# VectorE takes over the sums of squares, and two mean-square products move one part later

### Which function is being tuned?

```python
def _moe_ref(x, w1, w2, w3, w_out):
    h = np.maximum(np.maximum(x @ w1, x @ w2), x @ w3)
    return (h @ w_out).astype(np.float32)

def _moe2_ref(x, w_gate, w_val, w_out, rms_g):
    rms = np.sqrt(np.mean(x * x, axis=-1, keepdims=True) + 1e-06)
    xn = x / rms * rms_g
    g = xn @ w_gate
    silu = g * (1.0 / (1.0 + np.exp(-g)))
    val = xn @ w_val
    return (silu * val @ w_out).astype(np.float32)
```

### Which lines change?

GpSimd's `add_squares` is gone and VectorE has `sum_squares` in its place, the same operation on the same tiles. VectorE does it behind the first maximum of blocks f = 0 to 4. The low part of the sum stands behind the second maximum and ahead of `normalise`, where it stood behind `normalise`. The products with ones of blocks 2 and 3 stand one part (nine matmuls) later. ScalarE squares block 4 in f = 3, where it was f = 4. GpSimd's first sum of tokens waits until the sums of squares of blocks 0 to 3 are made. In layer 2 two reciprocals and one low part change their unit.

```diff
-MEANS = {(1, "w2"): 0, (2, "w2"): 1, (3, "w1"): 2, (4, "w1"): 3, (5, "w2"): 4}
+MEANS = {(1, "w2"): 0, (2, "w2"): 1, (3, "w2"): 2, (4, "w2"): 3, (5, "w2"): 4}
...
-EARLY = {F2 - 5: ("m5",), F2 - 4: ("m2",), F2 - 3: ("m3",), ...
+EARLY = {F2 - 4: ("m5", "m2"), F2 - 3: ("m3",), ...
...
-            def add_squares(b, step):
-                pool.wait_ge(squared, KC * (b + 1))
-                if step == 1:
-                    pool.wait_ge(sum_ready, 2 * b + 1)
-                nc.gpsimd.tensor_tensor(rms[:, b % 4, :], rms[:, b % 4, :], square_at(b, step), ALU.add).then_inc(sum_ready, 1)
...
                 (c, i), (d, j) = SUMS[name]
+                pool.wait_ge(sum_ready, 8)
...
-            for b in range(4):
-                add_squares(b, 0)
-                add_squares(b, 1)
             sum_tokens(0, "m4")
             low_out(0)
             sum_tokens(0, "m3")
             sum_tokens(0, "m1")
-            add_squares(4, 0)
-            add_squares(4, 1)
             sum_tokens(0, "m6")
             sum_tokens(0, "m7")
             for m in range(UNITS):
                 s, f = divmod(m, F2)
-                if m == 0:
-                    add_squares(5, 0)
-                    add_squares(5, 1)
...
-                    if f in (1, 2, 4):
-                        b = {1: 2, 2: 3, 4: 4}[f]
-                        if f == 4:
-                            for name in ORDERS[0][:3]:
-                                high_tokens(0, name)
+                    if f in (1, 2, 3):
                         for c in range(KC):
-                            square(b, c)
+                            square(f + 1, c)
+                    if f == 4:
+                        for name in ORDERS[0][:3]:
+                            high_tokens(0, name)
...
+            def sum_squares(b, step):
+                dve.wait_ge(squared, KC * (b + 1))
+                if step == 1:
+                    dve.wait_ge(sum_ready, 2 * b + 1)
+                nc.vector.tensor_tensor(rms[:, b % 4, :], rms[:, b % 4, :], square_at(b, step), ALU.add).then_inc(sum_ready, 1)
...
             def tail(f, part):
                 if part == "w2":
+                    if f < 5:
+                        sum_squares(f, 0)
+                        sum_squares(f, 1)
                     if f in (2, 3):
                         reciprocal_rms(f - 2)
...
                 if part == "w3":
+                    if f < 5:
+                        sum_low(f)
                     if f in (2, 3):
                         normalise(f - 2)
...
                 if part == "out":
-                    if f < 5:
-                        sum_low(f)
...
-                if s == 0 and 8 <= f <= 9:
-                    reciprocal_rms(4, f - 8)
+                if s == 0 and f in (7, 9):
+                    reciprocal_rms(4, (f - 7) // 2)
...
                 if m == 0:
+                    sum_squares(5, 0)
+                    sum_squares(5, 1)
                     sum_low(5)
```

More of the change, by code:

```diff
@@ L122, in summed @@
     return len(SUMS) * s + [n for n in ORDERS[s] if n in SUMS].index(name) + 1
-EARLY = {F2 - 5: ("m5",), F2 - 4: ("m2",), F2 - 3: ("m3",), F2 - 2: ("m4", "b32"), F2 - 1: ("b31", "m1"), 0: ("m6", "m7")}
+EARLY = {F2 - 4: ("m5", "m2"), F2 - 3: ("m3",), F2 - 2: ("m4", "b32"), F2 - 1: ("b31", "m1"), 0: ("m6", "m7")}
 def early(s, f):
```

### Where does the old version spend its time?

The page is one execution under the profiler, slowest core; times in us unless marked ns, Lnnn a source line. Parts: engine busy times, 40 slices in busy tenths (PEclk is TensorE's granted clock), DMA queues, the critical chain, the costliest instruction groups (busy, mean ns, idle before and its releaser), DMA issues.

```text
span 847.1 us, 13785 instructions
## 1 busy us (share of the span) xinstructions
PE 826.0 (98%) x5184; PEld 675.6 (80%) x5184; DVE 499.3 (59%) x879; ACT 345.1 (41%) x753; POOL 216.2 (26%) x216
## 2 busy tenths in 40 slices
PE   8999999999999999997899999999999999999998
PEld 6889987787877887875678878888887888888886
DVE  5776644544535534355567777667776667665554
ACT  3655443443444444362463333342333334323224
POOL 4524454455455553232320002100001010000000
PEclk8999999999999999998999999999999999999999
DMA  8823445445445442242023243225332233532201
GB/s 261 261 74 108 135 128 179 140 128 181 137 128 180 138 129 75 85 168 75 1 93 112 75 162 137 84 87 185 112 113 91 81 109 112 187 112 89 80 1 75
DMA packets 62145, 101.76 MB, mean 120 GB/s; under 512 B 5472, under 2 KB 43936, under 8 KB 62080
## 3 DMA queue, kind: packets, MB, share of 16 engines
q1 hardware_dynamic: 51808, 81.96, 29.8%
q10 hardware_dynamic: 10272, 18.93, 6.7%
HBM read 80.81 MB, written 18.87 MB: 118 GB/s over the span
## 4 chain that ended last, share of the span: by engine, by line
PE 90%; DVE 4%; issue 2%; DMA 1%; POOL 1%; SPq 1%; ACT 1%; DVEq 0%; ACTq 0%; POOLq 0%
PE h_b L751 10%; PE h_b L753 10%; PE h_b L752 10%; PE h_b L625 6%; PE h2y_b L625 6%; PE h2y_b L627 5%; PE h2y_b L626 5%; PE h_b L626 5%; PE h_b L627 5%; PE y_b L626 4%; PE y_b L625 4%; PE y_b L627 4%; PE at_b L588 3%; PE at_b L611 3%; PE at_b L627 2%
## 5 line engine op out<-in xcount | busy, mean ns | idle before, releaser
L625 PE MATMUL h_b<-xh,Wh 128*128 128x512 f32 (+1 forms) x246 | 93.5, 380 | 1.8 <-DVE Wl L1210 1.7
L751 PE MATMUL h_b<-XRh,Wh 128*128 128x512 f32 x240 | 93.8, 391 | 1.2 <-ACT hB L1103 1.1
L752 PE MATMUL h_b<-XRl,Wh 128*128 128x512 f32 x240 | 93.4, 389 | 0.0
L753 PE MATMUL h_b<-XRh,Wl 128*128 128x512 f32 x240 | 93.4, 389 | 0.0
L626 PE MATMUL h_b<-xl,Wh 128*128 128x512 f32 (+1 forms) x246 | 90.2, 366 | 0.0
L627 PE MATMUL h_b<-xh,Wl 128*128 128x512 f32 (+1 forms) x246 | 89.5, 364 | 0.0
L1079 ACT CAST hh<-hB 128x512 fp32r<-128x512 f32 x54 | 33.6, 622 | 119.9 <-DVE hB L1427 119.1
L1155 DVE COPY_PREDICATED A<-mask,at_b 128x512 f32<-128x512 uint32 x46 | 34.2, 743 | 72.2 <-issue 51.5
L548 POOL TENSOR_TENSOR xt<-x 128x512 f32<-128x512 f32 x15 | 21.8, 1463 | 178.5 <-DVE x L1319 97.0
L854 ACT ACTIVATE A<-ident,cur 128x128 f32<-128x128 f32 x192 | 61.2, 392 | 13.5 <-DVE cur L1139 12.7
L751 PE MATMUL h_b<-xh,Wh 128*128 128x512 f32 x156 | 61.0, 391 | 2.0 <-ACT hB L1103 1.1
(11 more groups left out here) (189 smaller groups left out, 1921.2 us busy)
## 6 DMA issues: line engine op xcount, KB each, us to landing
Wh<-mix_hi_dram SPq DMA_DIRECT2D x36, 576.0 KB, 3.9
Wl<-mix_lo_dram SPq DMA_DIRECT2D x36, 576.0 KB, 5.0
kbuf<-in_kT SPq DMA_DIRECT2D x24, 256.0 KB, 4.0
rbuf<-in_rT SPq DMA_DIRECT2D x24, 256.0 KB, 5.0
knbuf<-in_k SPq DMA_DIRECT2D x24, 192.0 KB, 3.1
vbuf<-in_v SPq DMA_DIRECT2D x24, 192.0 KB, 5.1
x<-in_wA SPq DMA_DIRECT2D x6, 768.0 KB, 8.0
x<-in_gv ACTq DMA_DIRECT2D x12, 384.0 KB, 3.4
```

Source lines behind the costliest of these rows:

```text
L625: nc.tensor.matmul(bank[:, 0:n], hi, xhi, start=first, stop=False)
L751: nc.tensor.matmul(bank, hi, xhi, start=first, stop=False, skip_group_check=True)
L752: nc.tensor.matmul(bank, hi, xlo, start=False, stop=False, skip_group_check=True)
L753: return nc.tensor.matmul(bank, lo, xhi, start=False, stop=True, skip_group_check=True)
```

### How fast was the old version?

| what | before |
|---|---|
| time, median of 3 runs | 848.13 us (846.95 to 848.32) |
| the profiled execution: its time, its span | 848.87 us, 847.1 us |
| TensorE busy (matmuls) | 826.0 us, 98% |
| VectorE, ScalarE, GpSimd busy | 499.3, 345.1, 216.2 us |
| TensorE in 365 to 375 us of the span | 10.00 us busy, 46 matmuls, clock 1.00 |
| in 375 to 435 us, by tens | 8.02, 8.00, 8.02, 6.70, 9.90, 8.77 us busy |
| matmuls in the same tens | 32, 33, 29, 28, 39, 35 |
| granted clock in the same tens | 0.90, 0.93, 0.83, 0.93, 0.90, 1.00 |
| TensorE in 445 to 505 us | 60.00 us busy |

### Faster or slower?

Change in run time: -1.7%.

The kernel after takes 833.32 us, median of 4 runs (832.04 to 834.4), beside 848.23 us for the kernel before (4 runs): ratio 0.9825, 95% interval 0.9807 to 0.9844. It is 14.9 us faster. The prediction was 837.5 us, range 834 to 842.5: the direction was right, and the gain was undervalued by 4.2 us.

What follows compares the result with a forecast made beforehand. TensorE sets the time and starves in 375 to 435 us, with 17.4 us to be had; less 1.8, 1.5, about 1 and some 2.5 us, that gives 10.6 us gained: 837.5 us, range 834 to 842.5.

Steps and rivals of the forecast that it cites:

- its four terms: Taken off 17.4 us in 375 to 435 us: 1.8, 1.5, about 1 at unit 0, some 2.5 around block 5's product.
- layer 2 is full and merely starts earlier: Layer 2: TensorE busy 60.00 of 60 us, so no gain inside it, only an earlier start.
- the gap of block 2: TensorE's wait of about 2.0 us at block 2: closes, with a net 2.8 us off VectorE's chain.
- block 4's: Gap of 3.3 us at block 4: goes with its slow stretch, as GpSimd's additions leave the chain.
- the two rounds: Blocks 2 and 3: VectorE's round about 10.5 us with 1.4 us more, against 8.2 us for TensorE's.
- a wait of 1.8 us at block 3: Block 3: some 1.8 us of its gap of about 4.0 us stay, because VectorE's round exceeds TensorE's.
- the product of block 4: Block 4's product with ones: starts 9 to 10 us earlier.
- 1.5 us of slow clock behind block 3: Behind the wait left at block 3: a slow TensorE clock costing 1.5 us.
- about 1 us back at the first unit of layer 2: Unit 0 of layer 2: ScalarE, with the last token parts and a table load, comes late, about 1 us back.
- around block 5's product: Some 2.5 us of waits stay around the product of block 5.
- The strongest way to slower: VectorE, with 12 more operations, becomes the chain; gaps move, clock stays low, about 851 us; slower overall given 0.03.

Runs made afterwards that it cites:

- the fastest kernel: The kernel after, with the additions of squares back on GpSimd and block 4's behind its first sum of tokens: 831.03 us, ratio 0.9792.

### Why the direction was right and the size was not

**The main cause.** TensorE executes in a fixed order, and in layer 1's last group it stood before the products with ones until VectorE had written the low part of a sum of squares: 9.6 us in four waits, with a granted clock of 0.83 to 0.93 in most of that stretch of the profiled execution. The gain comes from the new order of this work. With the new order alone (low parts ahead of the norms, two products one part later, block 4 squared and added earlier), additions still on GpSimd and layer 2 unchanged, the kernel took 833.22 us beside 848.00 us for the one before, a ratio of 0.9827; the full change has 0.9825. With nothing but the low parts of blocks 0 to 3 moved ahead of the norms it took 839.11 us beside 848.00. With nothing but the additions moved to VectorE it took 845.93 beside 848.79 us. A part of the gain is clock that is no longer lost behind waits: at an equal mean clock of 0.994 the kernel before took 845.0 and 845.8 us and the one after 834.4 us, 10.6 to 11.4 us less and not 14.9.

**Which step failed.** The forecast was 837.5 us, with 834 us as its lower end, and 833.32 us were measured. The sum for the stretch from 375 to 435 us came out almost right: 10.6 us forecast, 11.4 measured (50 matmuls more, at 0.2275 us). That is in part luck, since its four terms were off by 0.6 to 1.5 us each, in both directions, as the next paragraphs say. What put the time outside the range is what the prediction held at nothing: that layer 2 is full and merely starts earlier. Two waits there, 2.3 us, went away; with them the forecast would have been 835.2 us. Another 1.3 us of the profiled pair were chance, from the clock at the start of the program.

**Right: what starves TensorE and that it would end.** The prediction said that waits for low parts and the slow clock behind them hold some 17 us, and that the gap of block 2 closes and block 4's disappears. In the trace after, waits for low parts are 0.5 us and the granted clock is 1.00 in each stretch of 10 us from 375 to 435 us.

**Mis-sized: the two rounds.** The prediction counted about 10.5 us on VectorE from one low part to the next, 8.2 us on TensorE, and left a wait of 1.8 us at block 3. The low parts start at 379.95 and 389.72 us, 9.8 us apart, and the wait was 0.5 us. TensorE's round was too short as well: 8.2 us are 36 matmuls of 0.2275 us, without the two of the product with ones. With the new order and the additions on GpSimd, where nothing held TensorE, the products of blocks 2, 3 and 4 started 8.6 us apart (382.03, 390.64 and 399.26 us). The records of VectorE's instructions overlap, so a sum of their lengths is too long:

```profile
379.34 0.69 DVE L1179 TENSOR_TENSOR hl<-hB,hh 128x512 fp32r<-128x512 f32 x1 [0.69 <-ACT hh L819]
379.95 0.68 DVE L1298 TENSOR_TENSOR ssl<-rms,ssh 128x512 fp32r<-128x512 f32 x1
380.55 2.07 DVE L1311 SCALAR_TENSOR_TENSOR x<-x,gcol,rms 128x512 f32<-128x512 f32 x3
```

An operation of 0.69 us is followed by the next after 0.61, and three norms of 0.75 take 2.07 and not 2.25 us. The prediction put the product of block 4 9 to 10 us earlier; counted from the first product with ones it started 12.0 us earlier (35.5 us behind it, 47.5 before).

**Wrong: 1.5 us of slow clock behind block 3.** The prediction took it for certain that a slow stretch follows a wait. After the waits of 0.5, 1.7 and 0.7 us that are left the clock stayed at 1.00. It isn't certain even for long waits: with the low parts alone moved, TensorE waited 3.3 us for block 4, and the stretch had 1.00. The kernel with nothing changed but m5 of layer 2, which it takes later, runs the same code up to there as the kernel before and has the same waits of 2.0, 4.0 and 3.3 us; in its trace only the wait of 4.0 us was followed by a slow stretch (0.83), in that of the kernel before all three were. Over 18 runs the kernel before took 845.0 us at a mean clock of 0.994 and 851.8 us at 0.984. The Trainium skill, "TensorE: Matmul & The Clock Gate", section "What's actually happening", says of a kernel's start that the count of slow matmuls is run-variable: "the same kernel measures 6, 11, or 14 cold-MMs depending on the HAM phase at kernel start" (HAM is its name for the clock gate). The traces agree at the start: with the same code there, 20 to 40 us had a granted clock of 0.89 in the kernel before and 1.00 in the kernel after. That it holds behind waits in mid-kernel too is what the runs here show.

**Missed: 2.3 us in layer 2.** The prediction read 445 to 505 us, 60.00 of 60 busy with matmuls, as "layer 2 is full and merely starts earlier". Two waits of 1.1 us lay outside it: one right behind its end, in 486 to 511 us (23.87 of 25 us busy, ScalarE's late SiLU at 507.78), the other in 636 to 661 us (23.86 of 25). The change casts m5 of the next tokens one unit later, behind the unit whose norms it needs. With this alone the kernel took 843.83 us beside 848.79 us (2 to 3.4 us less at equal mean clock), and both waits were gone. With the new order and the additions on GpSimd, the kernel took 833.22 us without the changes in layer 2 and 831.03 us with them (on two chips).

**Undervalued cost: the additions on VectorE.** The prediction gave about 1 us back at the first unit of layer 2, to ScalarE. It was 2.4 us (1.7 and 0.7), and it was VectorE, 84% busy from 375 to 435 us (50.66 of 60), which had the last maximum and the last low part of layer 1 late. With the additions on GpSimd and all else as in the kernel after, those waits are gone and the kernel took 831.03 us beside 848.79 us (ratio 0.9792, the full change 0.9825; the two intervals overlap a little and the kernels did not run side by side; from the first product with ones to the end their traces, one execution each, differ by 3.4 us). The two things that were missed nearly cancel: 2.3 us won in layer 2, 2.3 to 3.4 us lost to the additions.

**Nearly right: around block 5's product.** The prediction kept 2.5 us there. In the trace after, TensorE doesn't wait for block 5's low part, and 0.9 us of another wait stays as before. Another 0.8 us went in gaps of 0.05 to 0.16 us between matmuls from 411 to 415 us, which the list of waits leaves out. With the smaller gaps beside the wait of 0.9 us it is about 1.9 us.

**The strongest way to slower** was that VectorE would become the chain in each round. It is close to it: TensorE waits for it at block 3 (0.5 us) and at the first unit. But the norms taken off the way to the product weigh more (2.1 us and more a round) than the two additions put on it (1.4 us).

How the gain of the low parts alone divides can be read in one pair of executions: from the first product with ones to the end they differ by 481.9 - 472.5 = 9.4 us. Of these 5.6 are waits for low parts (9.6 less 4.0), and the clock lacked 5.1 us in 375 to 435 us before and nothing there with the low parts moved. Together that is 1.3 us more than 9.4; 0.3 of it is a new wait for the last low part of layer 1, the rest lies in gaps too small for the list of waits, as far as known. As a slow stretch behind a wait comes and goes between executions, the clock's part is that of this pair.

### What carries over to other kernels?

Where a fixed queue (VectorE's here) feeds an engine that sets the time, first put what that engine asks for next ahead of what is needed a round later. Moving one subtraction of 0.69 us ahead of three norms was worth 8 to 9 us (6.4 to 7.2 at equal clock), and moving twelve additions to an engine on which they take half as long was worth about 3 us in the old order and cost 2.3 to 3.4 in the new one. Where time is lost behind waits, compare runs at equal mean granted clock too: here 3.5 to 4.3 us of a difference of 14.9 were clock. Look through the list of waits over the whole span, not through a few stretches, before calling a stage full: two waits of 1.1 us on a cast whose input is written in the same unit were seen at once there.

### What did the runs show of the hardware?

VectorE and GpSimd hold each other up. First VectorE, then GpSimd in the kernel after, 388 to 397 us:

```profile
390.32 3.74 DVE L1311 SCALAR_TENSOR_TENSOR x<-x,gcol,rms 128x512 f32<-128x512 f32 x3
393.98 0.68 DVE L1171 TENSOR_TENSOR hB<-h_b,hA 128x512 f32<-128x512 f32 x1
394.58 2.26 DVE L1294 TENSOR_TENSOR rms<-rms,xraw 128x512 f32<-128x512 f32 x2
```

```profile
390.98 1.86 POOL L531 TENSOR_TENSOR Wl<-wos,Wh 128x768 fp32r<-128x768 f32 x1 [5.00 <-ACT Wh L973]
...
394.20 1.30 POOL L543 TENSOR_TENSOR xt<-x 128x512 f32<-128x512 f32 x1 [1.35 <-DVE x L1311]
```

Three norms took 3.74 us beside a GpSimd operation of 1.86 us, 2.07 without one. Two additions took 2.26 us beside one of 1.30 us, 1.48 without. The Trainium skill, "SBUF — State Buffer", section "Who interferes with whom", says that a VectorE instruction with two inputs in SBUF contends with a GpSimd instruction that reads SBUF. The trace agrees: 1.7 and 0.8 us here. GpSimd is held up as well: in the kernel before one sum of tokens took 1.29 us at 407.28 us, with VectorE idle, and 1.66 us at 381.91 us, beside a low part on VectorE. Additions on GpSimd do the same to VectorE: in the kernel before a low part of 0.69 us took 1.75 us beside two of them (at 369.23 us, the additions 367.68 to 370.41). They were nevertheless the better choice; I take it that most of their 2.7 us a block fell where VectorE waited anyway, but no run measured that by itself.

The granted clock behind a wait varies between executions of the same code: 1.00 around a wait of 3.3 us in one, 0.93 and 0.90 around and behind it in another, and a wait of 2.0 us was followed by 0.43 us per matmul in one and by 0.23 in the other. With the waits gone the scatter is smaller: 830.8 to 831.9 us over 4 runs of the fastest kernel, 845.0 to 851.8 over 18 of the one before (though 4 runs show less of a range than 18).
